# Attention and two FFNs: block 3's exponential moved behind the second gate, block 1's values ahead of block 0's

## What was changed

On ScalarE the exponential of block 3 leaves the prolog and stands behind the gate of chunk 1 in tile 0, between two table loads. On VectorE block 3's maximum and its subtraction stand behind the low parts of the first weights. Block 1's values, rounding and low part come ahead of block 0's. TensorE waits for block 3's subtraction ahead of the second product of chunk 0.

```diff
@@ -454,7 +454,7 @@
             load_weights(2)
             sp.wait_ge(s_done, SUB)
             load_weights(3)
-            sp.wait_ge(o_done, 1)
+            sp.wait_ge(o_done, 2)
             sp.dma_start(home.v, v_blocks[SUB]).then_inc(v_in, 16)
             sp.wait_ge(o_done, SUB)
             load_weights(4)
@@ -567,7 +567,7 @@
 
             def values(a, at):
                 if a < SUB:
-                    pe.wait_ge(pt_by_act, a + 1)
+                    pe.wait_ge(pt_by_act, max(a, 1) + 1)
                     if a > 0:
                         pe.wait_ge(pt_by_dve, a)
                 else:
@@ -594,7 +594,7 @@
                 pe.wait_ge(w_in_hi_made, s + 1)
                 if s == 0:
                     pe.wait_ge(x_hi_made, SUB)
-                    pe.wait_ge(x_split, SUB - 1)
+                    pe.wait_ge(x_split, 1)
                 last = (w_hi, x_lo) if s == 0 else (w_lo, x_hi)
                 for n, (w, x) in enumerate(((w_hi, x_hi), (w_lo, x_hi) if s == 0 else (w_hi, x_lo), last)):
                     if n == (1 if s == 0 else 2):
@@ -647,6 +647,8 @@
 
                 x_now = x_at(T)
                 for s in range(CHUNKS):
+                    if first and s == 0:
+                        pe.wait_ge(s_less_max, plain(SUB))
                     second_product(T, s, free=not first)
                     if s + LEAD < CHUNKS:
                         first_product(T, s + LEAD, x_now, check_w=first)
@@ -850,10 +852,10 @@
             scores(fourth)
             turn_probs(1, second)
             turn_probs(2, third)
+            pe.wait_ge(v_in_1, 16)
+            values(1, second)
             pe.wait_ge(v_in, 16)
             values(0, home)
-            pe.wait_ge(v_in_1, 16)
-            values(1, second)
             pe.wait_ge(v_in_2, 16)
             values(2, third)
             product_by_passes(0)
@@ -903,9 +905,9 @@
                                     at.ps[HD * c:HD * c + HD, c, :])
                 move.then_inc(pt_by_act, 1)
 
-            def round_block(a, T, u, at=home):
-
-                act.wait_ge(o_done, a + 1)
+            def round_block(a, T, u, at=home, nth=None):
+
+                act.wait_ge(o_done, nth or a + 1)
                 if a >= SUB and a + 1 < BLOCKS:
                     act.wait_ge(s_done, a + 2)
                 act.copy(x_part(x_hi, T, u), value_part(at)).then_inc(x_hi_made, 1)
@@ -1048,6 +1050,10 @@
                     if first and s == 0:
                         split_first_weights(1, 1)
                         split_first_weights(2, 1)
+                    if s == 1 and first:
+                        act.preload_act_table_set(EXP_SET)
+                        softmax_exp(SUB, fourth)
+                        act.preload_act_table_set(GATE_SET)
                     if s == 1 and not first:
                         empty_y(T - 1)
                     if not last and s - LEAD in SECTIONS:
@@ -1108,13 +1114,12 @@
             spread_turned(0, home)
             spread_turned(1, second, parts=(0,))
             spread_turned(2, third, parts=(0,))
-            round_block(0, 0, 0, home)
-            round_block(1, 0, 1, second)
+            round_block(1, 0, 1, second, 1)
+            round_block(0, 0, 0, home, 2)
             round_block(2, 0, 2, third)
             split_first_weights(1, 0)
             split_first_weights(2, 0)
             split_first_weights(0, 1)
-            softmax_exp(SUB, fourth)
             act.preload_act_table_set(GATE_SET)
             act.wait_ge(bias_set, 1)
             tile(0, first=True)
@@ -1193,9 +1198,9 @@
                 dve.tensor_copy(at.pt[HD:P].rearrange("p e r q -> p (e r) q"),
                                 at.ps[HD:P, 1, :].rearrange("p (g q) -> p g q", q=HD)).then_inc(pt_by_dve, 1)
 
-            def rest_of_block(a, T, u, at=home):
-
-                dve.wait_ge(x_hi_made, a + 1)
+            def rest_of_block(a, T, u, at=home, nth=None):
+
+                dve.wait_ge(x_hi_made, nth or a + 1)
                 dve.tensor_tensor(x_part(x_lo, T, u), value_part(at), x_part(x_hi, T, u).bitcast(F32),
                                   ALU.subtract).then_inc(x_split, 1)
 
@@ -1492,15 +1497,15 @@
             softmax_norm(1, second)
             softmax_norm(2, third)
             spread_turned(1, second)
-            softmax_max(SUB, fourth)
+            rest_of_first_weights(0, 0)
             spread_turned(2, third)
-            rest_of_block(0, 0, 0, home)
-            rest_of_block(1, 0, 1, second)
-            rest_of_first_weights(0, 0)
+            rest_of_block(1, 0, 1, second, 1)
+            rest_of_block(0, 0, 0, home, 2)
             rest_of_block(2, 0, 2, third)
-            softmax_less_max(SUB, fourth)
             rest_of_first_weights(1, 0)
             rest_of_first_weights(2, 0)
+            softmax_max(SUB, fourth)
+            softmax_less_max(SUB, fourth)
             rest_of_first_weights(0, 1)
             rest_of_first_weights(1, 1)
             tile(0, first=True)
```

## The computation

```python
scores = scale * np.matmul(q_c, k_c.transpose(0, 1, 2, 4, 3))
scores = scores - np.max(scores, axis=-1, keepdims=True)
attn = np.exp(scores)
attn = attn / (np.sum(attn, axis=-1, keepdims=True) + 1e-09)
x = np.matmul(attn, v_c)             # 2304 tokens x 512 after the reshape
h = x @ w_in                         # 512 x 2048
g = h * np.tanh(softplus(h))         # mish
x = g @ w_out                        # 2048 x 512
h = x @ w2_in
g = where(h >= 1, h, where(h <= -1, 0, (h + 1) ** 2 / 4))
out = g @ w2_out
```

## The kernel as it stood

| | before |
|---|---|
| median of 3 runs | 799.98 us (799.47 to 800.35) |
| the profiled execution | 798.83 us, span 797.0 us |
| PE busy | 788.5 us (99%) |
| DVE busy | 553.9 us (69%) |
| ACT busy | 321.4 us (40%) |
| granted PE clock | full in all 40 slices |
| chain that ended last | PE 96%, DVE 2%, ACT 1% |

### Profiler output for the unedited kernel

How to read it: one execution, slowest core, us unless ns; L and a number is a source line. 1 busy time by engine, 2 the same in 40 slices (tenths; PEclk the granted TensorE clock), 3 DMA queues, 4 the chain that set the end, 5 groups by cost and what they waited for, 6 DMA issues and landing times.

```text
span 797.0 us, 14506 instructions
## 1 busy us (share of the span) xinstructions
PE 788.5 (99%) x6022; PEld 777.2 (98%) x6022; DVE 553.9 (69%) x940; ACT 321.4 (40%) x435; POOL 0.7 (0%) x6
## 2 busy tenths in 40 slices
PE   7999999999999999999999999999999999999998
PEld 7999999999999999999999999999999999999998
DVE  6988567546755664664545678778788999888883
ACT  6555132313313231321334446446778543333331
POOL 0000000000000000000000000000000000000000
PEclk9999999999999999999999999999999999999999
DMA  8453244234525323354132243342876456444421
GB/s 300 165 178 113 79 148 139 87 113 133 176 86 170 119 108 113 113 177 167 49 137 93 104 174 118 133 166 99 298 250 214 137 162 196 132 133 132 132 81 53
DMA packets 74658, 113.15 MB, mean 142 GB/s; under 512 B 6240, under 2 KB 47712, under 8 KB 74592
## 3 DMA queue, kind: packets, MB, share of 16 engines
q1 hardware_dynamic: 74160, 111.44, 41.6%
q10 hardware_dynamic: 432, 0.79, 0.3%
HBM read 69.21 MB, written 42.99 MB: 141 GB/s over the span
## 4 chain that ended last, share of the span: by engine, by line
PE 96%; DVE 2%; ACT 1%; DMA 0%; issue 0%
PE ps L641 9%; PE ps L643 8%; PE ps L642 8%; PE ps L624 8%; PE ps L622 8%; PE ps L623 8%; PE ps L675 7%; PE ps L677 7%; PE ps L678 7%; PE ps L769 7%; PE ps L770 6%; PE ps L768 6%; PE ps L795 2%; PE ps L579 1%; PE ps L796 1%; PE ps L547 1%
## 5 line engine op out<-in xcount | busy, mean ns | idle before, releaser
L935 ACT ACTIVATE raw<-ps 128x384 f32<-128x384 f32 x96 | 47.2, 492 | 259.6 <-PE ps L624 258.0
L641 PE MATMUL ps<-xg_hi,w_all 128*128 128x384 f32 x384 | 130.3, 339 | 0.5 <-DVE xg_lo L1236 0.5
L642 PE MATMUL ps<-xg_lo,w_all 128*128 128x384 f32 x384 | 128.3, 334 | 0.0
L643 PE MATMUL ps<-xg_hi,w_all 128*128 128x384 f32 x384 | 128.3, 334 | 0.0
L624 PE MATMUL ps<-xg_hi,w_all 128*128 128x384 f32 x376 | 125.7, 334 | 0.0
L622 PE MATMUL ps<-xg_hi,w_all 128*128 128x384 f32 x376 | 125.6, 334 | 0.0
L623 PE MATMUL ps<-xg_lo,w_all 128*128 128x384 f32 x376 | 125.6, 334 | 0.0
L1215 DVE CAST xg_hi<-raw 128x384 fp32r<-128x384 f32 x96 | 34.3, 357 | 77.0 <-PE ps L643 76.8
L769 PE MATMUL ps<-w_all,xg_hi 128*128 128x256 f32 x286 | 80.9, 283 | 0.0
L768 PE MATMUL ps<-w_all,xg_hi 128*128 128x256 f32 x286 | 80.8, 283 | 0.0
L770 PE MATMUL ps<-w_all,xg_lo 128*128 128x256 f32 x286 | 80.8, 283 | 0.0
(11 more groups left out here) (120 smaller groups left out, 1547.6 us busy)
## 6 DMA issues: line engine op xcount, KB each, us to landing
g_scratch<-raw SPq DMA_DIRECT2D x48, 384.0 KB, 2.5
raw<-g_scratch SPq DMA_DIRECT2D x144, 128.0 KB, 2.5
sums<-raw SPq DMA_DIRECT2D x16, 896.0 KB, 5.1
raw<-sums SPq DMA_DIRECT2D x16, 896.0 KB, 4.9
raw<-w_in SPq DMA_DIRECT2D x24, 256.0 KB, 3.3
raw<-w_out SPq DMA_DIRECT2D x24, 256.0 KB, 4.2
raw<-q_blocks SPq DMA_DIRECT2D x18, 256.0 KB, 4.9
raw<-v_blocks SPq DMA_DIRECT2D x18, 256.0 KB, 3.0
```

Of the source, the lines that this page charges most:

```text
L641: pe.matmul(bank, wh, gh, start=(s == 0), stop=False)
L642: pe.matmul(bank, wh, gl, start=False, stop=False)
L643: mm = pe.matmul(bank, wl, gh, start=False, stop=(s == CHUNKS - 1))
```

## On the chip

The edit hardly moved the run time (+0.3%).

The changed kernel took 802.23 us (median of 8 runs, 800.74 to 802.64), the kernel before 799.31 us in 8 runs of the same comparison (798.69 to 800.38). The ratio is 1.003, 95% interval 1.0021 to 1.0039: slower by 2.9 us. The profiled executions lie 1.9 us apart (800.74 and 798.83 us; spans 799.0 and 797.0), which leaves about 1 us for something the profile of the changed kernel doesn't hold.

What follows compares the result with a forecast made beforehand. VectorE, and behind it ScalarE, was taken to set the end through TensorE's wait ahead of chunk 1's second product. That wait adds 2.05 us, 2.0 us after the gain at the start, giving 802.0 us, range 801.0 to 802.8.

Steps and rivals of the forecast that it cites:

- Where the wait is: TensorE ahead of chunk 1's second product: the 0.5 us wait for VectorE's low part of g, where any delay is paid in full.
- The size of the wait: Ahead of chunk 1's second product: 3.24 us more in ScalarE's queue turn the 0.5 us wait into about 2.5 us.
- The gate of chunk 1: On ScalarE: without the earlier exponential and its wait it comes about 0.83 us sooner, from 23.06 to 22.23 us.
- Nothing gives it back: Queues behind the wait keep their distances, so the 2.05 us added, 2.0 us after the start's gain, stay to the end.
- The rival: TensorE's first stage starts sooner and the weights' casts find slack: near 800.2 us; time within 0.2% was given 19%.
- The 0.05 us that the forecast gave to the start: At the start on VectorE: a 0.69 us block maximum gives way to a 0.68 us low part, put at 0.05 us gain.

## Afterwards

### Why the time is right and one step of the prediction is missing

**Where the wait is: right.** The forecast took the 0.5 us wait of TensorE ahead of the second product of chunk 1, for the low part of g (the gated chunk) from VectorE, as the place where VectorE, and behind it ScalarE, sets the end. It grew to 2.7 us, and no other wait from 14 us on grew by more than 0.2 us. With the exponential moved alone it was 2.6 us (801.83 against 799.20 us); with the blocks' order swapped alone 0.5 us (799.26 against 799.20 us).

**The size of the wait: right.** The exponential and two table loads were put at 3.24 us in ScalarE's queue, the cast behind them at 25.97 us, the end of g's low part at 30.26 us; measured were 3.26 us (22.73 to 25.99), 25.99 us and 30.30 us. The gate of chunk 1 was put at 22.23 us and came at 22.25. (One sum of the forecast is 0.02 us off: the 22.71 and 3.24 us behind its 25.97 make 25.95.) The spans of the profiled executions differ by 2.0 us, as forecast. The Trainium skill (ScalarE: Activation LUTs, What ACT_TABLE_LOAD costs) gives about 1283 ns for the load and about 1380 ns for a drain, 2.66 us in all for every switch to a different set. This trace agrees on the load (1.28 us) and not on the drain, and the trace decides here: the load began 0.02 us after the gate's end and the exponential 0.01 us after the load's.

**Nothing gives it back: right for the wait, to 0.14 us.** At the last matmul the changed kernel was still 1.94 of 2.08 us late.

**The rival, that the removed exponential lets TensorE's first stage start sooner and the casts find slack: fell.** The first product started at 17.10 us before and after, and the casts had no slack, as the wait shows. The 0.05 us that the forecast gave to the start weren't there either.

**What the sum left out: the clock.** It had 2.0 us as the whole loss. The medians differ by 2.9 us, because behind a gap of 2.7 us the granted clock fell in some executions: in two of the three profiled ones that had this gap open, and by their spans in most of the others. Behind the gap of 0.5 us of before it stayed at full speed in the profiled execution. Ten of thirteen executions of the changed kernel had spans of 800.4 to 801.0 us, three of 799.0 to 799.3. Where a trace caught it, the product behind the gap ran at 1.2 GHz, its matmuls 0.32 us apart instead of 0.17, which cost 1.4 to 1.6 us, of which some 0.4 us were made up by 76 us, so 0.9 to 1.2 us in the end. With 11 matmuls of zeros in the gap, and the product behind it starting at the same 30.44 us, the kernel took 800.91 us, the changed one beside it 802.54 us, and its profiled execution kept the full clock. That leaving TensorE idle there costs time beyond the wait is shown by this; that the fall of the clock alone is worth all of the 1.6 us is not, as a traced execution with it was 0.7 us late already ahead of the gap. The Trainium skill (TensorE: Matmul & The Clock Gate, Part 1: The HAM clock gate) says that the clock is set by how busy TensorE has been recently, over a window that is free-running, so that the same kernel measures differently from run to run. The two profiled executions of the changed kernel, with the same gap of 2.7 us, one fallen and one not, agree.

**The sum's base.** The forecast added 2.0 us to 799.98 us, the median of three runs; over eight runs before stood at 799.31 us. This error of 0.7 us upward and the missing 0.9 us of the clock nearly cancel, so 802.0 met 802.23 us partly by luck.

**The main cause.** The exponential with its two table loads was put ahead of two weight casts that VectorE's queue needs before it can split the gated chunk 1: TensorE waits 2.7 instead of 0.5 us, and in two of three profiled executions with this wait it then ran most of its next product at half the clock. Put behind these casts, with all its table loads, the same exponential leaves no wait, and the kernel takes 798.51 against 799.20 us (ratio 0.9992, 0.9983 to 1.0002), which is no measurable gain over before, but 3.7 us under the changed kernel's 802.23 us, and 3.3 us under the 801.83 us that the exponential moved alone took in the same comparison.

### What to carry to other kernels

An engine's queue order is a dependency: before something is moved into a slack, ask which instruction now stands behind it, and what another engine has queued behind that one. Here the slack was real 1.7 us further down the same queue, behind two casts (the first table load began at 24.48 instead of 22.75 us). And where a move opens a gap of microseconds in front of TensorE, price the clock as a second term and read the spans of single executions, since one profile may catch the execution in which it didn't fall.

### What the runs showed of the hardware that wasn't expected

TensorE's granted clock fell around an idle gap of only 2.6 to 2.7 us (in two of three profiled executions that had this gap open), to 0.50, and stayed there while TensorE was busy again (low from 31.7 to 35.1 us in the one, 30.0 to 33.4 us in the other). In the second TensorE had been idle for only 2.3 us when the clock fell. In the first the product had already run at full clock for 0.5 us:

```profile
31.16:31.66 0.50, 0.50 (x3) 0.50 (x4) 0.47 (x2) 0.44 (x1) 0.00 (x0) 1.00 0.06 25
31.66:32.00 0.34, 0.34 (x3) 0.34 (x2) 0.31 (x2) 0.00 (x0) 0.00 (x0) 0.50 0.03 12
```

Falls also stand in the span's last microseconds, behind the last matmul, where they cost nothing: with the casts ahead of the exponential, an execution at 0.999 had its fall in the last 1.5 us. A granted clock of 0.997 for an execution need not cost anything either, as spans of 797.4 us of before come with both 0.997 and 1.0; no such execution was traced, so where its falls lie isn't known.

A float32 matmul of zeros of 128 columns shows as two records and took 0.218 us, where eight such matmuls earlier in the program had seemed to take 0.13 us each: those were eight records of four matmuls (the kernel asks for four there).
